# Second feed-forward of a fused attention block: remainders from GpSimd to VectorE, stores behind later loads, another order at entry and end

## The chip, the core and the metric

One core of a Trainium2 chip runs the whole kernel in one launch. The metric is the device time of a launch in microseconds (us). Five engines work side by side, each on its own list of instructions in order, and meet at semaphores: TensorE (PE in the profile) with its weight loads (PEld), VectorE (DVE), ScalarE (ACT), GpSimd (POOL), and SyncE (SP), which issues all loads and stores.

## What is computed

Clustered attention over 2 sequences of 768 rows and 8 heads, a first feed-forward with a mixing step, and a second feed-forward. The change touches the second one and the seam in front of it:

```python
def _moe_ref(x, U, V, w_ch1, w_ch2):
    u = x + (x.transpose(0, 2, 1) @ U @ V).transpose(0, 2, 1)
    return u + np.maximum(u @ w_ch1, 0.0) @ w_ch2        # 512 -> 2048 -> 512

def _moe2_ref(x, w_in, conv_w, w_out):                   # 512 -> 1024 -> 512
    h = np.maximum(x @ w_in, 0.0)
    hp = pad(h, 1 row of zeros on either side)
    conv_out = sum(conv_w[k] * hp[:, k:k + 768, :] for k in range(3))
    gate = 1.0 / (1.0 + np.exp(-conv_out))
    return h * gate @ w_out
```

## The kernel before, in words

**Products in two parts.** Every float32 operand of a product is split into a rounded part (hi, type fp32r) and the remainder (lo = value - hi), and a product is three matmuls: hi·hi, hi·lo, lo·hi. So each weight tile needs a ScalarE cast (hi) and a subtraction (lo), and so does each tile of hidden values.

**Tiles.** A feed-forward runs over tiles of 128 hidden features. The first one has 16 tiles per sequence, the second 8. The list `SECTIONS` counts them all as e; the second feed-forward begins at e = BASE and has N2 = 16 tiles, n = 0 to 15, the first 8 for sequence 0. For each tile TensorE does an up product (`up`, L1172: 24 matmuls of 128x384 into PSUM banks 6 and 7, which all tiles share) and a down product (in the first feed-forward L1211, over four groups j of 128 output features; in the second L1223: 18 matmuls of 128x512 into banks 0 to 5, summed over the 8 tiles of a sequence). Weight A of a tile is for up, weight B for down.

**One tile n of the second feed-forward.** ScalarE: relu out of PSUM into `h_pad` (L707), middle tap times h (L713). VectorE: the two outer taps (`convolve`, two passes, L997 and L1003). ScalarE: sigmoid into `gate`, in two halves (`open_gate`, L723). VectorE: h times gate in halves (L1014, first part of `gate_and_split`). ScalarE: rounds it into the hidden tile's hi (`high_gated`, L730). VectorE: the hidden tile's remainder (L1019, second part of `gate_and_split`). ScalarE also casts weight A of tile n + 2 (`high_A`, L630) and weight B of tile n (`high_B`, L636); their remainders are `low_A` (L501) and `low_B` (L506), on GpSimd. Gate and split of tile n run one tile late, behind the convolution of tile n + 1, save for tile 0.

**Between the two feed-forwards.** The result of sequence 1 stands in PSUM when the second feed-forward begins. VectorE adds the low part of the input to it (`total_up`, L1039, four pieces), the high part is added by `add_high` (L516), the sum is rounded by ScalarE (`high_total`, L734) and its remainder taken by `low_total` (L521). For sequence 1 these stand among the second feed-forward's tiles: GpSimd does two of the eight pieces (four `add_high`, then four `low_total`) per tile in tiles 1 to 4 of its list. They are needed by up 8. `total_up` empties the banks that down 0 overwrites; `down` waits for it bank by bank (`opened`).

**Order.** Each engine's order is written out by hand. TensorE: up 0, the last down of the first feed-forward, up 1, then up n + 2 and down n by turns; at the end up 14, two banks of down 12, up 15, the rest of down 12, down 13, 14 and 15. An up waits for the relu of the tile before (`freed`) and for `low_A`; a down for the hidden tile's remainder and for `low_B`. SyncE: for each tile the load of A (waits for `low_A` of tile n - 2), the three taps (wait for a convolution), the load of B (waits for `low_B` of tile n - 2). The result of sequence 0 is copied out of PSUM at n = 9 (`take_out`, ScalarE L769 and VectorE L1048 by turns, three banks each) and stored by SyncE (L378) in six stores of 256 KB, behind the loads of A for tiles 10 and 11 and ahead of the loads of B 10, B 11 and A 12.

**Names in the trace.** Buffers are reused, so the trace shows older names: q_A and k_A are the hidden tile's hi and lo, q_B and k_B weight B's hi and lo, qk_scaled the gated tile, probs the middle tap and the half-done convolution, x the sum `total` and the output tiles.

Of the kernel before, what the change touches and what calls it, by code (L numbers as in the profile page):

```python
# [26 lines left out]
F32 = mybir.dt.float32  # L27
F32R = mybir.dt.float32r
BF16 = mybir.dt.bfloat16
ALU = mybir.AluOpType  # L30
# [8 lines left out]
def build(nc, q_T, k_T, v, centroids, U, V, w_ch1, w_ch2, w_in, conv_w, w_out, out):  # L39
# [4 lines left out]
    NT = S // P  # L44
# [22 lines left out]
    with ctx:  # L67
# [224 lines left out]
        def _(sp):  # L292
# [61 lines left out]
            def load_A(f, e, par, mlp, wait=True):  # L354
                if wait:
                    sp.wait_ge(wA_lo_done, e - 1)
                    sp.sem_inc(passed_sp, 1)
                sp.dma_start(rawA[par][:], (w1_tiles if mlp == 1 else win_tiles)[f]).then_inc(rawA_loaded[par], 16)
# [7 lines left out]
            def load_taps(f, n, par):  # L366
                if n >= 2:
                    sp.wait_ge(conv_done, n - 1)
                sp.dma_start(conv_sb[par][:], conv_tiles[f]).then_inc(taps_loaded[par], 16)
# [4 lines left out]

            def store(b):
                for i in range(NT):
                    sp.wait_ge(out_dve if i % 2 else out_act, b * (NT // 2) + i // 2 + 1)
                    sp.dma_start(out[b, i * P:(i + 1) * P, :], out_sb[:, i, :]).then_inc(stored, 16)  # L378
# [3 lines left out]
            for at, tiles, b, mlp in SECTIONS[:B]:  # L382
                with sp.Fori(0 if at else 1, tiles // 2) as g:
                    for par in range(2):
                        load_both(2 * g + par, at + 2 * g + par, par, mlp)
            for n in [n for n in range(N2) if n not in (FF2 + 2, FF2 + 3)]:
                f = n % FF2
                load_A(f, BASE + n, n % 2, 2)
                load_taps(f, n, n % 2)
                load_B(f, BASE + n, n % 2, 2)  # L390
                if n == FF2 + 1:
                    for m in (n + 1, n + 2):
                        load_A(m % FF2, BASE + m, m % 2, 2)
                        load_taps(m % FF2, m, m % 2)
                    store(0)
                    for m in (n + 1, n + 2):
                        load_B(m % FF2, BASE + m, m % 2, 2)
            store(B - 1)
# [4 lines left out]
        def _(pool):  # L403
# [130 lines left out]
            for at, tiles, b, mlp in SECTIONS[:B]:  # L534
# [10 lines left out]
                if at + tiles < BASE:  # L545
                    tile(at + tiles, 0, mlp)
            for n in range(N2):
                tile(BASE + n, n % 2, 2, tail=n + 2 >= N2)
                if 1 <= n <= SPREAD:
                    spread_sums(n - 1, B - 1)  # L550


        @block.scalar
        def _(act):
# [216 lines left out]
            for n in range(N2):  # L771
                e, last = BASE + n, n == N2 - 1
                front(n, halved=last)
                if n >= 2:
                    open_gate(n - 1)
                if n + 2 < N2:
                    high_A(e + 2, e // 2 + 1, n % 2)
                if n >= 2:
                    high_gated(n - 1)
                if n == FF2 + 1:  # L780
                    take_out(0)
                if last:
                    open_gate(n, halved=True)
                high_B(e, e // 2, n % 2)
                if n == 0:
                    open_gate(0)
                    high_gated(0)
                if 2 <= n <= 1 + KT // 2:
                    for j in (2 * n - 4, 2 * n - 3):
                        high_total(B - 1, j)  # L790
# [5 lines left out]
        def _(dve):  # L796
# [253 lines left out]
            for at, tiles, b, mlp in SECTIONS[:B]:  # L1050
                with dve.Fori(0, tiles // 2 - 1) as g:
                    tile(at + 2 * g + 1, 1)
                    tile(at + 2 * g + 2, 0)
                tile(at + tiles - 1, 1)
                if at + tiles < BASE:
                    tile(at + tiles, 0)
                    total_up(b, at + tiles)
            for n in range(N2):
                convolve(n, halved=n == N2 - 1)
                if n == 0:  # L1060
                    total_up(B - 1, BASE)
                    gate_and_split(0)
                if n >= 2:
                    gate_and_split(n - 1)
                if n == FF2 + 1:
                    take_out(0)
            gate_and_split(N2 - 1)
            take_out(B - 1)
# [3 lines left out]
        def _(pe):  # L1072
# [122 lines left out]

            def down(e, par, mlp, first=False, before=None, tiles=range(NT), closing=False):
                pe.wait_ge(wB_lo_done, e + 1)
# [4 lines left out]
                if mlp == 1:  # L1202
                    for j in range(KT):
                        lo = j * S
# [11 lines left out]
                else:  # L1216
                    for t in tiles:
# [7 lines left out]
                        if closing and t < NT - 1:  # L1225
                            last.then_inc(out_ready, 1)
                if mlp == 1 or tiles[-1] == NT - 1:
                    last.then_inc(down_done, 1)
# [113 lines left out]
            for s, (at, tiles, b, mlp) in enumerate(SECTIONS[:B]):  # L1342
# [11 lines left out]
                up(at + tiles, 0, nb)  # L1354
                down(at + tiles - 1, 1, mlp)

# [10 lines left out]

            mlp_now[0] = 2
            up2(1)
            for n in range(N2 - 4):  # L1370
                up2(n + 2)
                down2(n)
            up2(N2 - 2)
            down2(N2 - 4, tiles=range(2))
            up2(N2 - 1)
            down2(N2 - 4, tiles=range(2, NT))
            for n in range(N2 - 3, N2):
                down2(n)

# [33 lines left out]
```

## Time and profile before

| | us |
|---|---|
| median of 3 runs | 714.59 |
| lowest and highest run | 713.58, 716.31 |
| the profiled execution | 716.08 |
| its span, first to last instruction | 714.2 |
| TensorE busy | 684.2 |
| VectorE, ScalarE, GpSimd busy | 368.9, 358.9, 282.9 |

The profile is of one execution. Its span is 1.9 us shorter than its time. Busy times of different engines lie beside each other and don't add up. The trace counts in us from the first instruction; the second feed-forward begins at about 552 and ends at 714.

### The profile page before, as it was taken

To read this page: it belongs to the slowest core of one execution; us is meant where nothing else is said; L and a number is where in the kernel's file an instruction comes from. 1 tells how busy PE (TensorE), PEld (TensorE's weight loads), DVE (VectorE), ACT (ScalarE), POOL (GpSimd) and SP (SyncE) were. 2 spreads that over 40 slices of the span, in tenths; PEclk is the share of its full clock that TensorE was granted. 3 is DMA by queue.
4 is the path that set the end of the run, shared out by engine and by line. 5 is a ranking of instruction groups with operands and counts; after the bars stand their busy time and mean duration, and the time that the engine had idled before them with its cause. 6 is when DMAs were issued, how large, how long until landed. Compare 5 with 4: busy or idle time off the path is not lost. (4 is left out here: it accounts for less than half of the span.)

```text
span 714.2 us, 12999 instructions
## 1 busy us (share of the span) xinstructions
PE 684.2 (96%) x4292; PEld 634.0 (89%) x4292; DVE 368.9 (52%) x691; ACT 358.9 (50%) x730; POOL 282.9 (40%) x270
## 2 busy tenths in 40 slices
PE   4999999999999999999999999999999898997996
PEld 3899999999999999999999999999999887896984
DVE  4788888888888877311111122111111667766454
ACT  3788877888887775322222222222222455555442
POOL 6545455444545201222233326722332378332220
PEclk9999999999999999999999999999999999998998
DMA  7754444555443400121122122211212212114102
GB/s 193 176 130 112 118 116 122 148 137 135 110 116 94 121 17 16 30 86 61 59 59 59 59 67 77 64 59 59 59 59 59 60 59 61 60 44 163 58 17 89
DMA packets 36545, 60.46 MB, mean 85 GB/s; under 512 B 8032, under 2 KB 14400, under 8 KB 36512
## 3 DMA queue, kind: packets, MB, share of 16 engines
q1 hardware_dynamic: 36512, 60.04, 30.2%
q8 instruction: 18, 0.29, 0.2%
q14 instruction: 15, 0.12, 0.1%
HBM read 36.53 MB, written 4.62 MB: 58 GB/s over the span
## 5 line engine op out<-in xcount | busy, mean ns | idle before, releaser
L501 POOL TENSOR_TENSOR wA_lo<-rawA,wA_hi 128x512 fp32r<-128x512 f32 x48 | 66.8, 1392 | 258.1 <-ACT wA_hi L630 258.1
L986 DVE SCALAR_TENSOR_TENSOR k_A<-psum,q_A 128x768 fp32r<-128x768 f32 x31 | 29.7, 958 | 217.7 <-ACT q_A L697 217.7
L1172 PE MATMUL psum<-act_hi,wA_hi 128*128 128x384 f32 x384 | 128.6, 335 | 2.3 <-ACT h_pad L707 2.3
L1172 PE MATMUL psum<-act_hi,wA_lo 128*128 128x384 f32 x384 | 128.5, 335 | 0.0
L1172 PE MATMUL psum<-act_lo,wA_hi 128*128 128x384 f32 x384 | 128.4, 334 | 0.0
L697 ACT ACTIVATE q_A<-psum 128x768 fp32r<-128x768 f32 x31 | 25.2, 812 | 190.9 <-PE psum L1172 190.9
L858 DVE TENSOR_REDUCE neg_max<-psum 128x1 f32<-128x768 f32 x96 | 91.7, 955 | 35.1 <-PE psum L1110 34.2
L869 DVE TENSOR_TENSOR probs_T_lo<-psum,probs_T_hi 128x384 fp32r<-128x384 f32 x192 | 101.4, 546 | 2.8 <-ACT probs_T_hi L591 2.6
L581 ACT ACTIVATE probs<-psum,neg_max 128x768 f32<-128x768 f32 x96 | 87.8, 914 | 1.0 <-DVE neg_max L858 0.8
L1211 PE MATMUL psum<-k_A,q_B 128*128 128x512 f32 (+1 forms) x256 | 86.7, 339 | 0.0
L1211 PE MATMUL psum<-q_A,q_B 128*128 128x512 f32 (+1 forms) x256 | 86.3, 337 | 0.0
L1211 PE MATMUL psum<-q_A,k_B 128*128 128x512 f32 (+1 forms) x256 | 86.3, 337 | 0.0
L1120 PE MATMUL psum<-identity,probs 128*128 128x128 f32 x576 | 83.8, 279 | 0.2 <-DVE probs_T_lo L869 0.2
L506 POOL TENSOR_TENSOR k_B<-rawB,q_B 128x512 fp32r<-128x512 f32 x48 | 65.0, 1355 | 35.2 <-ACT q_B L636 35.0
L1172 PEld LDWEIGHTS psum<-act_hi,wA_hi 128*128 128x128 f32 x384 | 72.1, 188 | 4.7 <-issue 2.6
L1138 PE MATMUL psum<-probs_T_hi,v_parts 128*128 128x256 f32 x288 | 74.6, 296 | 0.5 <-DVE x L905 0.5
L1172 PEld LDWEIGHTS psum<-act_lo,wA_hi 128*128 128x128 f32 x384 | 72.1, 188 | 2.0
L1108 PE MATMUL psum<-k_A,q_A 128*128 128x512 f32 x192 | 70.8, 369 | 1.8 <-ACT q_B L663 1.2
L1172 PEld LDWEIGHTS psum<-act_hi,wA_lo 128*128 128x128 f32 x384 | 72.1, 188 | 0.0
L591 ACT CAST probs_T_hi<-psum 128x384 fp32r<-128x384 f32 x96 | 45.9, 479 | 49.2 <-PE psum L1120 48.7
L1138 PE MATMUL psum<-probs_T_lo,v_parts 128*128 128x256 f32 x288 | 70.5, 281 | 0.0
L1120 PEld LDWEIGHTS psum<-identity,probs 128*128 128x128 f32 x576 | 64.5, 142 | 6.3 <-DVE probs_T_lo L869 2.8
(117 smaller groups left out, 1343.0 us busy)
## 6 DMA issues: line engine op xcount, KB each, us to landing
rawA<-in_moe_w_ch SPq DMA_DIRECT2D x32, 256.0 KB, 2.8
rawB<-in_moe_w_ch SPq DMA_DIRECT2D x32, 256.0 KB, 2.6
k_A<-qk_hi SPq DMA_DIRECT2D x32, 192.0 KB, 4.1
rawA<-in_moe_w_in SPq DMA_DIRECT2D x16, 256.0 KB, 2.9
rawB<-in_moe_w_out SPq DMA_DIRECT2D x16, 256.0 KB, 2.7
qk_raw<-in_q SPq DMA_DIRECT2D x16, 192.0 KB, 3.4
qk_raw<-in_k SPq DMA_DIRECT2D x16, 192.0 KB, 3.5
v_raw<-in_v SPq DMA_DIRECT2D x16, 192.0 KB, 2.4
```

Source lines behind the costliest of these rows:

```text
L501: pool.tensor_tensor(wA_lo[par][:], rawA[par][:], wA_hi[par][:].bitcast(F32), ALU.subtract).then_inc(wA_lo_done, 1)
L506: pool.tensor_tensor(wB_lo[par][:], rawB[par][:], wB_hi[par][:].bitcast(F32), ALU.subtract).then_inc(wB_lo_done, 1)
L581: nc.scalar.activation(probs[s][:], psum[:, s * 2 * BANK:s * 2 * BANK + S], ACT.Exp, bias=neg_max[:, i % 4:i % 4 + 1], scale=1.0, accum_ou ...
L591: nc.scalar.copy(dst[:, 0:HT, :], bank(4, HT * P).rearrange("p (t n) -> p t n", t=HT)).then_inc(hi_a, 1)
L858: nc.vector.tensor_reduce(neg_max[:, i % 4:i % 4 + 1], psum[:, s:s + S], AX.X, ALU.max, negate=True).then_inc(maxed, 1)
L869: nc.vector.tensor_tensor(lo[:, t0:t1, cols], bank(b, (t1 - t0) * P).rearrange("p (t n) -> p t n", n=P), hi[:, t0:t1, cols].bitcast(F32), ...
L986: nc.vector.scalar_tensor_tensor(halves(hid_lo[par][:]), hidden, 0.0, halves(hid_hi[par][:].bitcast(F32)), ALU.max, ALU.subtract).then_inc ...
L1108: nc.tensor.matmul(psum[:, s + lo:s + hi], q_A[par][:, t * P:(t + 1) * P], k_A[par][:, lo:hi], start=True, stop=False)
L1120: last = nc.tensor.transpose(psum[:, at:at + P], probs[i % 2][:, t * P:(t + 1) * P], identity[:])
L1138: last = nc.tensor.matmul(bank(6, PAIR), v_parts[par][:, t, :, :].rearrange("p a d -> p (a d)"), part[slot][:, t, :], start=(t == 0 and i ...
L1172: last = nc.tensor.matmul(o, w[par][:, c, :], a[:, b, c, cols], start=(c == 0 and i == 0), stop=(c == KT - 1 and i == 2))
L1211: last = nc.tensor.matmul(psum[:, lo:hi], w[par][:, j * P:(j + 1) * P], a[par][:, lo - j * S:hi - j * S], start=(first and i == 0 and lo % ...
```

## The change

In the second feed-forward GpSimd has nothing left to do: `low_A`, `low_B`, `add_high` and `low_total` become VectorE instructions (128x512 and 128x768 with two inputs in SBUF, as before). VectorE's list waits once for GpSimd's last two. Per tile it then has convolution n, gate and split of n - 1, `low_A` of n + 2, `low_B` of n, and in tiles 2 to 5 two of the eight sums or remainders behind them. `total_up` goes from behind convolution 0 to behind convolution 1. ScalarE's `high_total` comes one tile later; at n = 0 `open_gate` goes ahead of `high_B`; tile 14's gate and split no longer wait for tile 15's convolution. TensorE does the last down of the first feed-forward in two halves, around up 1, and up and down by turns to the end. SyncE loads in plain order and issues two stores of sequence 0 behind each of the loads of B 12, 13 and 14.

```diff
@@ SyncE
-            def store(b):
-                for i in range(NT):
+            def store(b, rows=range(NT)):
+                for i in rows:
...
-            for n in [n for n in range(N2) if n not in (FF2 + 2, FF2 + 3)]:
+            for n in range(N2):
                 f = n % FF2
                 load_A(f, BASE + n, n % 2, 2)
                 load_taps(f, n, n % 2)
                 load_B(f, BASE + n, n % 2, 2)
-                if n == FF2 + 1:
-                    for m in (n + 1, n + 2):
-                        load_A(m % FF2, BASE + m, m % 2, 2)
-                        load_taps(m % FF2, m, m % 2)
-                    store(0)
-                    for m in (n + 1, n + 2):
-                        load_B(m % FF2, BASE + m, m % 2, 2)
+                if FF2 + 4 <= n < FF2 + 4 + NT // 2:
+                    store(0, range(2 * (n - FF2 - 4), 2 * (n - FF2 - 3)))
             store(B - 1)
@@ GpSimd
-            for n in range(N2):
-                tile(BASE + n, n % 2, 2, tail=n + 2 >= N2)
-                if 1 <= n <= SPREAD:
-                    spread_sums(n - 1, B - 1)
@@ ScalarE
                 front(n, halved=last)
-                if n >= 2:
+                if 1 < n < N2 - 1:
                     open_gate(n - 1)
                 if n + 2 < N2:
                     high_A(e + 2, e // 2 + 1, n % 2)
-                if n >= 2:
+                if 1 < n < N2 - 1:
                     high_gated(n - 1)
+                if n in (0, N2 - 2):
+                    open_gate(n)
                 if n == FF2 + 1:
                     take_out(0)
                 if last:
                     open_gate(n, halved=True)
                 high_B(e, e // 2, n % 2)
-                if n == 0:
-                    open_gate(0)
-                    high_gated(0)
-                if 2 <= n <= 1 + KT // 2:
-                    for j in (2 * n - 4, 2 * n - 3):
+                if n in (0, N2 - 2):
+                    high_gated(n)
+                if 3 <= n <= 2 + KT // 2:
+                    for j in (2 * n - 6, 2 * n - 5):
                         high_total(B - 1, j)
@@ VectorE
+            def low_A(e, par):
+                dve.wait_ge(wA_hi_done, e + 1)
+                nc.vector.tensor_tensor(wA_lo[par][:], rawA[par][:], wA_hi[par][:].bitcast(F32),
+                                        ALU.subtract).then_inc(wA_lo_done, 1)
+
+            def low_B(e, par):
+                dve.wait_ge(wB_hi_done, e + 1)
+                nc.vector.tensor_tensor(wB_lo[par][:], rawB[par][:], wB_hi[par][:].bitcast(F32),
+                                        ALU.subtract).then_inc(wB_lo_done, 1)
+
+            def add_high(b, j):
+                dve.wait_ge(acc_read, b * KT + j + 1)
+                nc.vector.tensor_tensor(total[:, j, :], total[:, j, :], act_hi[:, b, j, :].bitcast(F32),
+                                        ALU.add).then_inc(totalled, 1)
+
+            def low_total(b, j):
+                dve.wait_ge(total_hi, b * KT + j + 1)
+                nc.vector.tensor_tensor(act_lo[:, b, j, :], total[:, j, :], act_hi[:, b, j, :].bitcast(F32),
+                                        ALU.subtract).then_inc(total_lo, 1)
+
+            dve.wait_ge(wA_lo_done, BASE + 2)
+            dve.wait_ge(wB_lo_done, BASE)
             for n in range(N2):
                 convolve(n, halved=n == N2 - 1)
-                if n == 0:
+                if n == 1:
                     total_up(B - 1, BASE)
-                    gate_and_split(0)
-                if n >= 2:
+                if 1 < n < N2 - 1:
                     gate_and_split(n - 1)
+                if n + 2 < N2:
+                    low_A(BASE + n + 2, n % 2)
                 if n == FF2 + 1:
                     take_out(0)
+                low_B(BASE + n, n % 2)
+                if n in (0, N2 - 2):
+                    gate_and_split(n)
+                if 2 <= n <= 1 + KT // 2:
+                    for j in (2 * n - 4, 2 * n - 3):
+                        add_high(B - 1, j)
+                if 4 <= n <= 3 + KT // 2:
+                    for j in (2 * n - 8, 2 * n - 7):
+                        low_total(B - 1, j)
@@ TensorE (down takes rows, and counts as done with its last row and last bank)
-                down(at + tiles - 1, 1, mlp)
+                if nmlp == 1:
+                    down(at + tiles - 1, 1, mlp)
...
             mlp_now[0] = 2
+            down(BASE - 1, 1, 1, rows=range(KT // 2))
             up2(1)
-            for n in range(N2 - 4):
+            down(BASE - 1, 1, 1, rows=range(KT // 2, KT))
+            for n in range(N2 - 2):
                 up2(n + 2)
                 down2(n)
-            up2(N2 - 2)
-            down2(N2 - 4, tiles=range(2))
-            up2(N2 - 1)
-            down2(N2 - 4, tiles=range(2, NT))
-            for n in range(N2 - 3, N2):
-                down2(n)
+            down2(N2 - 2)
+            down2(N2 - 1)
```

## Rows read from the trace of the kernel before

**Rows 1.** Page, busy time by engine: us, share of the span, instructions.

```profile
PE 684.2 (96%) x4292; PEld 634.0 (89%) x4292; DVE 368.9 (52%) x691; ACT 358.9 (50%) x730; POOL 282.9 (40%) x270
```

**Rows 2.** Waits of TensorE from 480 us on: total us, times, longest.

```profile
PE psum L1223 <- DVE k_A L1019: 12.2, 5, 4.2
```

**Rows 3.** Timeline of TensorE: start, us, line, operation, [idle before, released by].

```profile
560.44 0.34 PE L1172 MATMUL psum<-act_hi,wA_hi 128*128 128x384 f32 x1
...
567.09 0.41 PE L1172 MATMUL psum<-act_hi,wA_hi 128*128 128x384 f32 x1 [2.33 <-ACT h_pad L707]
...
580.74 0.47 PE L1223 MATMUL psum<-q_B,q_A 128*128 128x512 f32 x1 [0.92 <-DVE k_A L1019]
...
601.22 0.47 PE L1223 MATMUL psum<-q_B,q_A 128*128 128x512 f32 x1 [1.81 <-DVE k_A L1019]
...
638.99 0.33 PE L1172 MATMUL psum<-act_hi,wA_hi 128*128 128x384 f32 x1
...
647.29 0.33 PE L1172 MATMUL psum<-act_hi,wA_hi 128*128 128x384 f32 x1
...
655.80 0.76 PE L1223 MATMUL psum<-q_B,q_A 128*128 128x512 f32 x1 [4.19 <-DVE k_A L1019]
...
662.54 0.34 PE L1172 MATMUL psum<-act_hi,wA_hi 128*128 128x384 f32 x1
...
689.07 0.40 PE L1223 MATMUL psum<-q_B,q_A 128*128 128x512 f32 x1
...
699.71 0.77 PE L1223 MATMUL psum<-q_B,q_A 128*128 128x512 f32 x1 [3.63 <-DVE k_A L1019]
```

**Rows 4.** Windows: stretch, length, busy by engine, granted clock, DMA share, GB/s.

```profile
656.00:658.00 2.00, 2.00 (x5) 1.59 (x6) 1.96 (x3) 0.25 (x1) 0.00 (x0) 0.50 0.84 245
...
700.00:702.00 2.00, 2.00 (x6) 1.52 (x6) 1.76 (x3) 1.12 (x3) 1.57 (x1) 0.50 0.00 0
```

**Rows 5.** Chain of work that ended last, in order of time: start, us, what.

```profile
695.57 0.62 DVE conv_all L1003
...
699.71 11.19 PE psum L1223 x36
```

**Rows 6.** Timeline of VectorE, columns as in rows 3.

```profile
559.37 1.93 DVE L1003 SCALAR_TENSOR_TENSOR conv_all<-h_pad,conv_sb,probs 128x768 f32<-128x768 f32 x1
561.22 3.54 DVE L1039 TENSOR_TENSOR x<-psum,act_lo 128x768 f32<-128x768 f32 x4
...
608.39 1.03 DVE L1019 TENSOR_TENSOR k_A<-qk_scaled,q_A 128x384 fp32r<-128x384 f32 x2 [0.24 <-ACT q_A L730]
...
612.67 1.02 DVE L1003 SCALAR_TENSOR_TENSOR conv_all<-h_pad,conv_sb,probs 128x768 f32<-128x768 f32 x1
613.61 1.02 DVE L1014 TENSOR_TENSOR qk_scaled<-h_pad,gate 128x384 f32<-128x384 f32 x2
```

**Rows 7.** Timeline of GpSimd.

```profile
560.44 2.01 POOL L506 TENSOR_TENSOR k_B<-rawB,q_B 128x512 fp32r<-128x512 f32 x1
...
570.14 2.00 POOL L506 TENSOR_TENSOR k_B<-rawB,q_B 128x512 fp32r<-128x512 f32 x1
```

**Rows 8.** Timeline of ScalarE.

```profile
565.31 0.93 ACT L730 CAST q_A<-qk_scaled 128x384 fp32r<-128x384 f32 x2 [3.04 <-DVE qk_scaled L1014]
566.14 0.81 ACT L707 ACTIVATE h_pad<-psum 128x768 f32<-128x768 f32 x1
...
575.61 0.62 ACT L630 CAST wA_hi<-rawA 128x512 fp32r<-128x512 f32 x1 [1.39 <-DMA rawA<-in_moe_w_in]
...
651.74 0.62 ACT L630 CAST wA_hi<-rawA 128x512 fp32r<-128x512 f32 x1 [5.62 <-DMA rawA<-in_moe_w_in]
```

**Rows 9.** Timeline of SyncE's queue: start and time of the issues.

```profile
642.09 4.40 SPq L378 DMA_DIRECT2D out<-x  x6
...
647.90 0.35 SPq L358 DMA_DIRECT2D rawA<-in_moe_w_in  x1
```

**Rows 10.** Windows of one tile, columns as in rows 4.

```profile
595.00:605.40 10.40, 8.59 (x45) 7.54 (x44) 9.89 (x7) 5.28 (x9) 9.11 (x6) 1.00 0.19 52
```

More of the change, by code:

```diff
@@ L1194, in opened, with down @@
                     pe.wait_ge(out_dve if b % 2 else out_act, NT // 2 * before[2] + b // 2 + 1)
-            def down(e, par, mlp, first=False, before=None, tiles=range(NT), closing=False):
+            def down(e, par, mlp, first=False, before=None, tiles=range(NT), closing=False, rows=range(KT)):
                 pe.wait_ge(wB_lo_done, e + 1)
@@ L1202, in down @@
                 if mlp == 1:
-                    for j in range(KT):
+                    for j in rows:
                         lo = j * S
@@ L1226, in down @@
                             last.then_inc(out_ready, 1)
-                if mlp == 1 or tiles[-1] == NT - 1:
+                if rows[-1] == KT - 1 and tiles[-1] == NT - 1:
                     last.then_inc(down_done, 1)
```

## The prediction, made before the change was run

> **What bounds the kernel now.** I read the page first: TensorE is busy for 96% of the span [rows 1], so only its idle time and its slow stretches can be won or lost. The list of waits then says where it waits: almost all of its waiting behind another engine is for the rounded remainder of the hidden tile in the second feed-forward, five waits and 12.2 us [rows 2]. The timeline of TensorE gives each place. One tile there is an up product and a down product, 8.30 us together with no gap (from one up start, 638.99, to the next, 647.29), so 4.15 us each [rows 3]. Against that pace there are three losses:
> - Entry. From the start of up 1 (560.44) to the start of down 3 (601.22) lie 40.78 us, but five ups and three downs are 33.2 us of work: 7.6 us lost, in four gaps of 0.9 to 2.3 us, three of them in rows 3 [rows 3]. A last gap of about 0.3 us follows at tile 5.
> - Middle. Up 11 starts at 647.29 and should be followed by down 9 at 651.45; it comes at 655.80, 4.35 us late, and lasts until 662.54, 6.74 us instead of 4.15 [rows 3]. The granted clock shows why: 0.50 after that gap, which is the 1.2 GHz level [rows 4]. Loss 4.35 + 2.6 = 6.95 us.
> - End. Thirty matmuls from 689.07 are 6.9 us; the last 36 should start at 695.97 and start at 699.71, 3.74 us late [rows 3]. They take 11.19 us in the chain of what ended last [rows 5], 8.4 us at full pace, with the granted clock again at 0.50 behind the gap [rows 4]. Loss 3.74 + 2.7 = 6.5 us.
>
> Together 7.6 + 0.3 + 6.95 + 6.5 = 21.3 us. No more than that can come from this stage. The 2.3 us gap did not lower the clock, gaps of 3.6 and 4.2 us did.
>
> **The price of the moved work.** GpSimd's two remainders per tile (128x512) go to VectorE, and in tiles 2 to 5 two sums or remainders of 128x768 each. The trace has none of them on VectorE. The nearest row is a two-input VectorE pass over 128x768 with GpSimd idle: 1.02 us [rows 6]. That makes 1.02 us for a wide one and, by columns, 0.68 us for a narrow one. From below a narrow one costs 0.51 us (a 128x384 half, two in 1.02) [rows 6]. From above take the same convolution pass while GpSimd works beside it, 1.93 us [rows 6, 7]: 1.29 us for a narrow one and 1.93 for a wide one. I take 0.68 and 1.02, because GpSimd is then empty for the whole stage.
>
> VectorE's tile is then two convolution passes (2.04), two gating halves (1.02), two remainder halves (1.03 behind a 0.24 wait) [rows 6], and 1.36 for the new narrow ones: 5.7 us, with two wide ones 7.7 us, against 8.3. The order matters more than the sum. The convolution starts some 1.9 us after an up ends (the relu, 0.81 [rows 8], and the middle tap, much the same). The hidden remainder of the tile before stands ahead of the moved work and is done at 1.9 + 4.3 = 6.2 us; TensorE wants it at 8.3. The moved work is done at 9.6 us, the next convolution wants VectorE at 10.2. It is hidden by 0.6 us in tiles 2 to 5; uncovered it would cost 3.4 us a tile there. What is removed with GpSimd's work is the stretching: the 1.93 us pass at the entry goes back to 1.02.
>
> **Entry.** The first half of the last down of the first feed-forward goes ahead of up 1, the other half behind it. The work is unchanged, so up 2 could start at 560.44 + 4.15 = 564.6, and started at 567.09 [rows 3] because its ScalarE relu sat behind tile 0's gating, and that behind the four PSUM sums, 3.54 us [rows 6]. The sums move behind convolution 1. New chain: convolution 0 ends at 559.37 + 1.02 = 560.4 [rows 6], gate 0.93 (priced as the two half casts [rows 8]), weight cast 0.62 [rows 8], its remainder 0.68, first gating half 0.51, two half casts 0.93 less an overlap of 0.1: relu 1 starts at 564.0. Up 2 followed the relu's start by 0.95 us (566.14, 567.09) [rows 3, 8], so it starts at 564.95: 0.35 lost instead of 2.5. The sums now stand behind relu, tap and convolution of tile 1, at 567.8 to 571.35; down 0, at 569.1, needs the first by then (568.7) and the last for its fifth bank at 571.9, so they cost nothing, with 0.3 to 0.5 us in hand.
> Tile 2 is the tight one. The sums push remainder B of tile 1 to 572.55 (572.14 before [rows 7]). SyncE queues the load of weight A of tile 4 behind that, and ScalarE reaches its cast 3.46 us later (570.14 + 2.00 to 575.61) [rows 7, 8]: 576.0. The cast of the gated tile waits behind it on ScalarE, so the hidden remainder is done 0.5 + 0.6 + 1.03 later, at 578.2. TensorE is free at 577.4: 0.9 us lost. Tile 3 comes out 1.1 us early and tile 4 1.6 us early. Entry: down 3 starts at 595.0 instead of 601.22, a gain of 6.2, and 0.3 for the later gap: **6.5 us**.
>
> **Middle.** Before, six stores (4.40 us of issue) stand ahead of the load of A 12, which is issued at 647.90 and reaches ScalarE's cast only at 651.74 after a 5.6 us wait [rows 8, 9]. Now that load goes ahead of all stores. It still waits for remainder B of tile 9, which stands behind VectorE's take-out of the result, some 9.2 us after up 9; 3.46 us later is 4.4 us after up 10. Cast, gated cast and remainder end at 6.5 to 6.7 us, needed at 8.3: hidden by 1.6 us. The stores go two at a time behind loads B 12, 13 and 14, and so ahead of A 13, 14 and 15. Two issues (4.40 / 6 x 2 = 1.5 us) plus up to 1 us of data put these casts at 4.2 to 5.2 us, still done by 7.1. Gain **6.95 us**, the clock's part included since no gap is left.
>
> **End.** Tile 14's gate no longer waits for up 15, so down 14 has its remainder about 1.4 us after up 15, wanted at 8.3 (down 13 fills the first 4.15). Tile 15: ScalarE is free 0.55 us after up 15; relu 0.81, half tap 0.61, four half passes of 0.62 [rows 5], second gate half 0.5, weight cast 0.62, its remainder 0.68, half gating, half cast, half remainder 0.5 each and some 0.3 us of handovers: 8.1 us, wanted at 8.3. Cover 0.2 us. Gain **6.5 us**.
>
> **Sum.** 6.5 + 6.95 + 6.5 = 20 us. The profiled execution took 716.08 us with a span of 714.2, 1.5 us over the median of the runs; 716.1 - 20 = 696.1 there, 714.6 - 20 = **694.6 us** as a median.
>
> **Rivals.**
> A. One of the three places stays stalled, by load latency or a cover of 0.2 to 0.6 us that doesn't hold. The best candidate is the middle: A 12 still waits for a VectorE that must first empty three banks, and three casts now follow stores. One place is worth 6.5 to 7 us: 701.4 us. For it speaks the 5.6 us wait behind the stores [rows 8, 9]; against it that only two are in front now.
> B. VectorE becomes the bound in tiles 2 to 5, its slow passes being its own and not GpSimd's doing. With the upper prices a tile there is 4.3 + 2 x 1.29 + 2 x 1.93 = 10.8 us, 2.5 over the pace, four times: 704.6 us. For it speaks that VectorE is already busy for 9.89 of 10.4 us in one tile [rows 10]; against it that the same pass takes 1.02 us wherever GpSimd rests [rows 6].
> The Trainium skill, "Perfetto Trace Analysis", section "Optimizing Scalar/DVE Operations", says that a saturated VectorE may be relieved onto ScalarE or even GpSimd, the reverse of this change. By that rule the time is B's. The same section warns that those two share a read port, so that moving work between them might not help; the two lengths of the convolution pass lean to the warning, hence B's small chance.
> C. Slower. Load, ScalarE cast and VectorE remainders now form one loop: remainder B of a tile lets the load of A three tiles on start, and that cast stands ahead of the hidden tile that VectorE must split before its next remainder B. By rows it is 3.46 + 0.5 + 0.6 + 1.03 + 1.36 = 6.95 us, under 8.3. It is slower than before only when the load part exceeds 3.46 + 1.35 + 20/13 = 6.35 us in every tile; at 7 us the 13 tiles add 28 us: 723 us. One load did take longer, that behind the six stores [rows 8]; none that had no store ahead of it came near.
> D. The gaps only move: each later tile loses what the earlier ones won, since the waits follow from the tiles' own chains. Then 714 us. Against it: tiles 8 to 10 already run without a gap [rows 3].
>
> **Chances.** Forecast 0.75, A 0.13, B 0.06, D 0.03, C 0.03. The best case is all 21.3 us and a median 1 us low: 692.5. A lies inside up to 702; B, C and D, 0.12, are left out. 0.5% (3.6 us) is about what a measurement tells from no change: faster 0.94 (forecast, A, B), same 0.03 (D), slower 0.03 (C).
>
> **What would show it.** GpSimd empty behind the first feed-forward; every convolution pass near 1.02 us; new remainders near 0.68 us; TensorE's gaps 0.35 us at up 2 and 0.9 us at down 1, nothing at downs 2, 3, 9 and 15; the granted clock at full in the last 60 us. Wrong would be a wait for ScalarE's cast of weight A in every tile (C), VectorE without idle time in tiles 2 to 5 (B), or a gap over 3 us with a clock of 0.50 behind it (A).

## The result, and the profile after

The changed kernel takes 696.86 us (median of 4 runs, 696.56 to 697.45) against 714.41 us of before, run beside it: a ratio of 0.9752, 95% interval 0.9731 to 0.9772. That is 2.3 us over the 694.6 us forecast and inside its range. The profiled execution has a span of 695.1 us, where the 714.2 us of before less the 20 us of the sum make 694.2.

The lines that answer to those of before come first: the page's busy times and its row of granted clocks (40 slices, tenths of full speed), with the same row of the kernel before under it, then all waits of TensorE behind 480 us in the changed kernel.

```profile
PE 678.0 (98%) x4292; PEld 630.6 (91%) x4292; DVE 368.1 (53%) x729; ACT 359.1 (52%) x730; POOL 220.2 (32%) x232
...
PEclk9999999999999999999999999999999999999999
```

```profile
PEclk9999999999999999999999999999999999998998
```

```profile
PE psum L1247 <- DVE k_A L1011: 1.7, 2, 1.1
PE psum L1196 <- ACT h_pad L698: 0.3, 1, 0.3
```

TensorE waits 2.0 us in the second feed-forward, where the hidden remainder alone cost it 12.2 us [rows 2], and the clock no longer falls in any slice. GpSimd lost 63 us of work, yet VectorE, which took over that work, is not busier (368.1 against 368.9): what it gained in instructions it lost in stretching. From 550 us on its new instructions take 27.8 us, and those that it had before (convolution, gating, hidden remainder) take 65.7 us instead of 91.5.

Next the timeline of TensorE in the changed kernel, all three places where it waits and the start of down 3 (595.03):

```profile
565.09 0.41 PE L1196 MATMUL psum<-act_hi,wA_hi 128*128 128x384 f32 x1 [0.28 <-ACT h_pad L698]
...
578.36 0.47 PE L1247 MATMUL psum<-q_B,q_A 128*128 128x512 f32 x1 [0.56 <-DVE k_A L1011]
...
595.03 0.40 PE L1247 MATMUL psum<-q_B,q_A 128*128 128x512 f32 x1
...
671.03 0.47 PE L1247 MATMUL psum<-q_B,q_A 128*128 128x512 f32 x1 [1.13 <-DVE k_A L1011]
```

Up 2 and down 1 wait where the forecast put them (0.35 and 0.9 us). The wait at 671.03 it did not have. It is ahead of down 12, the down product behind up 14; the expectations below call this place down 13. And VectorE's timeline in a tile with moved work:

```profile
593.59 0.68 DVE L1057 TENSOR_TENSOR k_B<-rawB,q_B 128x512 fp32r<-128x512 f32 x1
594.19 1.82 DVE L1067 TENSOR_TENSOR act_lo<-x,act_hi 128x768 fp32r<-128x768 f32 x2
597.10 1.02 DVE L989 SCALAR_TENSOR_TENSOR probs<-h_pad,conv_sb,probs 128x768 f32<-128x768 f32 x1 [1.09 <-ACT probs L704]
598.15 1.02 DVE L995 SCALAR_TENSOR_TENSOR conv_all<-h_pad,conv_sb,probs 128x768 f32<-128x768 f32 x1
599.09 1.02 DVE L1006 TENSOR_TENSOR qk_scaled<-h_pad,gate 128x384 f32<-128x384 f32 x2
```

The narrow remainder costs 0.68 us as priced, and two wide ones 1.82, under the 2.04 priced. Both convolution passes are at 1.02 us, and VectorE idles 1.09 us ahead of them. Behind the moved work of tiles 3, 4 and 5 it idles 0.53, 1.09 and 1.09 us, so the cover held there. Behind that of tile 2, which came late, it does not idle, and convolution 3 starts 1.3 us after its middle tap was ready; down 2 and down 3 still have no gap.

### The profile page after: what moved, and what is told of

Its sections match the earlier page's. It is cut to its first block and busy times, and to the rows that moved or that the text cites. A ratio compares the mean times of both kernels' runs of the same rounds, so it can differ in the third digit from the quotient of the medians.

```text
span 695.1 us, 13000 instructions
## 1 busy us (share of the span) xinstructions
PE 678.0 (98%) x4292; PEld 630.6 (91%) x4292; DVE 368.1 (53%) x729; ACT 359.1 (52%) x730; POOL 220.2 (32%) x232
## 5 line engine op out<-in xcount | busy, mean ns | idle before, releaser
L496 POOL TENSOR_TENSOR wA_lo<-rawA,wA_hi 128x512 fp32r<-128x512 f32 x34 | 44.4, 1307 | 206.6 <-ACT wA_hi L621 206.6
L1134 PE MATMUL psum<-k_B,q_B 80*128 80x512 f32 x192 | 62.8, 347 | 0.0
```

The lines of the kernel that those rows point to most:

```text
L496: pool.tensor_tensor(wA_lo[par][:], rawA[par][:], wA_hi[par][:].bitcast(F32), ALU.subtract).then_inc(wA_lo_done, 1)
L1134: last = nc.tensor.matmul(psum[:, s + lo:s + hi], q_B[par][:, t * P:(t + 1) * P], k_B[par][:, lo:hi], start=False, stop=True)
```

## The experiments

The runs below differ in their kernel of before by about 1 us (medians 714.41 to 715.67), so ratios are compared. Their intervals reach 0.002 to 0.003 to either side, 1.2 to 2.1 us; smaller differences are read from the traces alone, one execution each. Part of a difference in span can lie ahead of the second feed-forward. So the length of the stage itself is given too, from TensorE's timeline, first matmul of up 0 to end of the last matmul: 158.8 us before, 139.7 in the changed kernel.

### The stores alone

The changed kernel with SyncE's order of before:

```diff
...
-                if FF2 + 4 <= n < FF2 + 4 + NT // 2:
-                    store(0, range(2 * (n - FF2 - 4), 2 * (n - FF2 - 3)))
+                if n == FF2 + 1:
...
+                    store(0)
...
```

> The changed kernel (696.9 us) with SyncE's order of before: six stores at once, ahead of the loads of B 10, B 11 and A 12; all else as changed. My account (the middle loss was the stores' place alone): the cast of A 12 comes some 4 us late again, down 9 starts 3.7 us late with the granted clock at 0.50 behind it (6.3 us), and the 1.1 us gap at down 13 goes, because no store stands before A 15: 702 us (701 to 704). Rival (the moved work or the end order made the middle gain, or the transfers are hidden anyway): 695.7 to 697 us and no gap at down 9.

Measured: 0.9773 (0.9746 to 0.9800), 699.47 us. That is 698.2 on the scale of the change's 696.9, between the two expectations; as a time it can't be told from the change, whose 0.9752 lies inside the interval. The span is 697.1, 2.0 us over the change, but 0.7 of it lies ahead of the stage, which is 1.3 us longer. The timelines of ScalarE, VectorE and TensorE in this run, from the cast of A 12 to down 9:

```profile
645.45 0.62 ACT L626 CAST wA_hi<-rawA 128x512 fp32r<-128x512 f32 x1 [5.30 <-DMA rawA<-in_moe_w_in]
```

```profile
646.58 1.03 DVE L1016 TENSOR_TENSOR k_A<-qk_scaled,q_A 128x384 fp32r<-128x384 f32 x2 [4.22 <-ACT q_A L726]
```

```profile
647.76 0.47 PE L1252 MATMUL psum<-q_B,q_A 128*128 128x512 f32 x1 [2.01 <-DVE k_A L1016]
```

The load is as late as before (5.3 us of waiting, 5.6 in [rows 8]), but down 9 follows the cast's start by 2.3 us. In the kernel before it followed by 4.1 us (651.74 to 655.80 [rows 3, 8]). Rows of the kernel before that the prediction had not used, the timelines of GpSimd and of VectorE behind that cast, tell why:

```profile
652.43 1.27 POOL L501 TENSOR_TENSOR wA_lo<-rawA,wA_hi 128x512 fp32r<-128x512 f32 x1 [7.51 <-ACT wA_hi L630]
653.78 1.47 POOL L506 TENSOR_TENSOR k_B<-rawB,q_B 128x512 fp32r<-128x512 f32 x1
```

```profile
652.87 2.79 DVE L1019 TENSOR_TENSOR k_A<-qk_scaled,q_A 128x384 fp32r<-128x384 f32 x2 [4.53 <-ACT q_A L730]
```

The late cast released GpSimd's remainder and, by way of the hidden tile's cast behind it, VectorE's within half a microsecond, and VectorE's took 2.79 us instead of 1.03. So the stores' place made about 2 us of the 4.2 us gap and the meeting with GpSimd 1.8; the rest is a cast that comes 0.4 us sooner after up 11 here. At down 9 only both together gave a gap behind which the clock fell.

### GpSimd alone, and GpSimd with the stores

The changed kernel with the remainders and sums left on GpSimd; then that with the stores of before as well:

```diff
@@ GpSimd
+            for n in range(N2):
+                tile(BASE + n, n % 2, 2, tail=n + 2 >= N2)
+                if 2 <= n <= 1 + SPREAD:
+                    spread_sums(n - 2, B - 1)
@@ VectorE
-                    low_A(BASE + n + 2, n % 2)
...
-                low_B(BASE + n, n % 2)
...
```

> The changed kernel, but the remainders and sums stay on GpSimd; entry, stores and end as changed. My account (GpSimd beside VectorE stretches VectorE's two-input passes): convolution passes of 1.9 to 2.5 us in tiles 1 to 5 again, gaps of 1 to 2 us at downs 1 to 3, 3 to 5 us in all: 700 to 702 us. Rival (the order alone made the gain): 696.9 us or up to 1 us less, since VectorE has 1.4 us less to do per tile and the load of A doesn't wait behind it.

Measured: 0.9850 (0.9829 to 0.9871), 704.99 us; span 702.5 and stage both 7.4 us over the change. The direction is mine, the size more than I gave it. Its waits of TensorE, the timeline of VectorE beside GpSimd from down 1 on, and that of TensorE at down 3 and up 6:

```profile
PE psum L1220 <- DVE k_A L1015: 6.7, 8, 1.8
```

```profile
575.40 2.82 DVE L1015 TENSOR_TENSOR k_A<-qk_scaled,q_A 128x384 fp32r<-128x384 f32 x2 [1.58 <-ACT q_A L725]
579.10 1.64 DVE L993 SCALAR_TENSOR_TENSOR probs<-h_pad,conv_sb,probs 128x768 f32<-128x768 f32 x1 [0.89 <-ACT probs L708]
580.78 2.48 DVE L999 SCALAR_TENSOR_TENSOR conv_all<-h_pad,conv_sb,probs 128x768 f32<-128x768 f32 x1
```

```profile
597.43 0.47 PE L1220 MATMUL psum<-q_B,q_A 128*128 128x512 f32 x1 [1.82 <-DVE k_A L1015]
...
603.23 0.34 PE L1169 MATMUL psum<-act_hi,wA_hi 128*128 128x384 f32 x1
```

Eight gaps, in the last tiles too, where I had expected VectorE's spare time to cover the stretching: there the casts behind the stores come late and the remainder is stretched on top. The gaps are 4.7 us more than in the changed kernel. Part of what is left is a slow stretch that I had not expected: behind the 1.82 us gap the granted clock is at 0.50 (from 600 to 602 us), and down 3 takes 5.80 us instead of 4.15. That the order alone made the gain is refuted.

> The changed kernel with both the moved work kept on GpSimd and the stores where they were before; entry and end as changed. GpSimd kept alone gave 0.985, the stores put back alone 0.2% over the change. If the two are independent: 0.985 + 0.002 = 0.987 (706 us). My account by now (they meet at one place: the late cast of A 12 releases GpSimd's and VectorE's instructions at the same moment, so the late hidden remainder is stretched too, and the gap grows from 2 us to 4 us, long enough for the clock to fall): a gap of some 4 us at down 9, 0.50 behind it, 4 us over GpSimd kept alone: 0.991 (0.989 to 0.993).

Measured: 0.9875 (0.9845 to 0.9905), 707.56 us. As a time this doesn't decide: it is the value of independence, and its interval reaches into the other. The trace, of the slowest of the four runs, has the mechanism: down 9 waits 3.94 us, the longest of eight waits, with the granted clock at 0.50 behind it (the waits of TensorE, and a window with columns as in [rows 4]):

```profile
PE psum L1225 <- DVE k_A L1020: 10.9, 8, 3.9
```

```profile
656.00:658.00 2.00, 2.00 (x6) 1.63 (x5) 1.77 (x3) 0.07 (x1) 0.00 (x0) 0.50 0.65 245
```

The other gaps of GpSimd's kernel behind the stores (0.8, 0.3 and 1.5 us) shrink to one of 1.1 us when the stores go back. In the traces the two parts cost more together than apart: the stage is 11.6 us over the change, where GpSimd alone makes 7.4 and the stores alone 1.3. The medians, 8.8 us by ratio against 7.0 and 1.5, don't show this beyond their intervals.

### The move alone

The kernel before, with only the moved work on VectorE (the sums and their remainders in tiles 1 to 4, where GpSimd had them, and not in 2 to 5):

```diff
...
                 if n >= 2:
                     gate_and_split(n - 1)
+                if n + 2 < N2:
+                    low_A(BASE + n + 2, n % 2)
                 if n == FF2 + 1:
                     take_out(0)
+                low_B(BASE + n, n % 2)
...
```

> The kernel of before with only the moved work (remainders and sums on VectorE, at the places the change gives them); entry, stores and end as before. With the run that put the stores back alone in mind, my account is: the gaps at downs 1 to 3 go (5 us with the shorter one at up 2), at down 9 a gap near 2 us without a fall of the clock (4.8 us gained), the end stays at 3.6 us with the clock at 0.50: 10.4 us less than before, ratio 0.985 (0.983 to 0.988). Rival (three independent places, as the prediction had it): the middle's 7 us stay, 5 us less than before, ratio 0.993.

Measured: 0.9863 (0.9832 to 0.9893), 706.13 us: as I expected by then, and not the 0.993 of three independent places. TensorE's timeline at up 2 and down 9:

```profile
567.58 0.69 PE L1199 MATMUL psum<-act_hi,wA_hi 128*128 128x384 f32 x1 [2.27 <-DVE wA_lo L1056]
...
650.72 0.47 PE L1250 MATMUL psum<-q_B,q_A 128*128 128x512 f32 x1 [2.45 <-DVE k_A L1015]
```

Downs 1 to 3 have no gap, and down 9's is 2.45 us with full clock behind it. But up 2 still waits as long, where I had expected a shorter gap: remainder A of tile 2 is now VectorE's and stands behind the four sums and the gating. The clock is at 0.50 behind that wait, as it was not in the kernel before. So the move needs the new entry to pay in full.

### The end and the entry

The changed kernel with the end of before, then with the entry of before:

```diff
@@ TensorE, end (and tile 14 gated behind tile 15's convolution)
...
+            up2(N2 - 2)
+            down2(N2 - 4, tiles=range(2))
+            up2(N2 - 1)
+            down2(N2 - 4, tiles=range(2, NT))
...
@@ TensorE, entry (and total_up behind convolution 0)
-            down(BASE - 1, 1, 1, rows=range(KT // 2))
+            down(BASE - 1, 1, 1)
             up2(1)
-            down(BASE - 1, 1, 1, rows=range(KT // 2, KT))
```

> The changed kernel with the end of before: two banks of down 12, up 15, the rest of down 12, then downs 13, 14, 15, and tile 14 gated behind tile 15's convolution. My account: a gap of 3 to 4 us ahead of down 14 or 15 and the clock at 0.50 behind it, 6.3 us, less the 1.1 us gap at down 13, which this order covers: 702 us (701 to 704). Rival (the end gap came from GpSimd's stretching of VectorE and went with it): 696 to 697 us.

Measured: 0.9817 (0.9794 to 0.9840), 702.36 us; the stage is 5.1 us longer than the change's. The gap of 3.63 us is back to the hundredth [rows 3], with GpSimd idle, so it is the order's alone (TensorE's and that of tile 14's gating, which were put back together); the clock is at 0.50 behind it again (TensorE's timeline, then a window):

```profile
685.73 0.76 PE L1247 MATMUL psum<-q_B,q_A 128*128 128x512 f32 x1 [3.63 <-DVE k_A L1011]
```

```profile
686.00:688.00 2.00, 2.00 (x6) 1.52 (x6) 1.63 (x3) 0.72 (x3) 0.00 (x0) 0.50 0.00 0
```

> The changed kernel with the last down of the first feed-forward whole ahead of up 1, and the four PSUM sums behind convolution 0 again; all else as changed. My account: up 2 starts about 2.8 us later (the relu of tile 1 behind sums and gate of tile 0), the 0.6 us gap at down 1 goes: 699.1 us (698.3 to 700). Rival (VectorE without GpSimd beside it is fast enough for either order): 696.5 to 697.3 us.

Measured: 0.9795 (0.9773 to 0.9817), 700.94 us; 0.9795 of the 714.41 us is 699.8 us, inside the range given. The trace is of the fastest of the four runs, with a span of 697.5 us and a stage 2.7 us longer than the change's. Up 2 waits 2.96 us for the relu (TensorE's timeline, then a window):

```profile
567.46 0.41 PE L1196 MATMUL psum<-act_hi,wA_hi 128*128 128x384 f32 x1 [2.96 <-ACT h_pad L698]
```

```profile
568.00:570.00 2.00, 2.00 (x8) 2.00 (x7) 1.59 (x2) 1.48 (x3) 0.00 (x0) 0.50 0.01 4
```

The mechanism holds, and the gap at down 1 is gone. That the size holds too is partly luck: the fall of the clock behind up 2, some 1.7 us, was not expected, nor that the wait at down 12 would shrink from 1.13 to 0.34 us.

### What stretches VectorE

The changed kernel with idle GpSimd work beside it, which nothing waits for: two subtractions per tile that read SBUF (the edit below), or at the same place four `memset` fills of 128x768 that only write.

```diff
...
+                pool.wait_ge(mid_done, n + 1)
...
+                    pool.tensor_tensor(qk_raw[i][:, 0:BANK], spare[:, 0:BANK], spare[:, 448:448 + BANK],
+                                       ALU.subtract).then_inc(pool_chain, 1)
```

> The changed kernel with idle work on GpSimd: in each tile of the second feed-forward, from the middle tap on, two subtractions of 128x512 with both inputs in SBUF, on buffers that nobody uses any more; nothing waits for them. My account (a VectorE pass with two SBUF inputs and a GpSimd pass that reads SBUF hold each other up): the two convolution passes grow from 0.97 us to 1.3 us or more on the mean, and the time by 0 to 4 us, most of it in tiles 2 to 5, where VectorE has 0.6 us of cover. Rival (VectorE was stretched by something else that the change moved too, such as the order): 0.97 us and the same time.

> The same with GpSimd instructions that only write: four fills of 128x768 per tile, some 3 us of GpSimd time in each, at the same place. My account (it is the reading that meets VectorE's second input): convolution passes at 0.97 us, the time as changed, ratio 0.975. Rival (any GpSimd work on SBUF stretches VectorE): passes of 1.3 us or more and the time as with the subtractions.

VectorE's convolution passes and GpSimd's idle work, by line, first with the reads, then with the fills:

```profile
L996 DVE SCALAR_TENSOR_TENSOR probs<-h_pad,conv_sb,probs 128x768 f32<-128x768 f32 (+1 forms) x17 | 33.2, 1950 | 15.1 <-ACT probs L711 14.9
L1002 DVE SCALAR_TENSOR_TENSOR conv_all<-h_pad,conv_sb,probs 128x768 f32<-128x768 f32 (+1 forms) x17 | 28.4, 1668 | 0.6
L547 POOL TENSOR_TENSOR qk_raw<-U_turn 128x512 f32<-128x512 f32 x32 | 50.8, 1588 | 93.9 <-ACT probs L711 92.6
```

```profile
L1000 DVE SCALAR_TENSOR_TENSOR conv_all<-h_pad,conv_sb,probs 128x768 f32<-128x768 f32 (+1 forms) x17 | 16.5, 972 | 0.6
L994 DVE SCALAR_TENSOR_TENSOR probs<-h_pad,conv_sb,probs 128x768 f32<-128x768 f32 (+1 forms) x17 | 16.5, 970 | 29.5 <-ACT probs L709 29.3
L546 POOL MEMSET qk_raw<- 128x768 f32 x64 | 47.5, 742 | 83.8 <-ACT probs L709 81.1
```

With the reads the passes last 1.95 and 1.67 us on the mean and the kernel takes 712.83 us (0.9966, 0.9948 to 0.9983): GpSimd work that nobody waits for gives back 15 us, most of the gain. The mechanism was expected, the size was not: I had put it at 0 to 4 us. The stretch lies in the chain from relu to hidden remainder, and gaps open at up 2 (2.2 us), down 1 (2.5), between downs 3 and 12, and at down 15 (3.1), the three with a size given each with a slow stretch behind. With the fills, 47.5 us of GpSimd work, the passes stay at 0.97 us and the time at the change's (0.9734, 0.9708 to 0.9761). So it is the reading; whether one input read by GpSimd would do as much as the two here, no run shows.

The Trainium skill, "SBUF — State Buffer", section "Who interferes with whom", says that a VectorE instruction with two SBUF inputs contends with a GpSimd instruction that reads SBUF, and not with one that only writes. These two runs agree.

### The gap that was left, and a faster kernel

In the changed kernel, SyncE's issues (the load of B 14, two stores, the load of A 15), then ScalarE's cast of A 15:

```profile
661.97 0.33 SPq L364 DMA_DIRECT2D rawB<-in_moe_w_out  x1
662.35 0.91 SPq L378 DMA_DIRECT2D out<-x  x2
663.37 0.41 SPq L358 DMA_DIRECT2D rawA<-in_moe_w_in  x1
```

```profile
668.36 0.62 ACT L621 CAST wA_hi<-rawA 128x512 fp32r<-128x512 f32 x1 [4.07 <-DMA rawA<-in_moe_w_in]
```

The cast begins 5.0 us after the load's issue, and the hidden tile's cast, which doesn't need that load, stands behind it. VectorE's remainders B of tiles 10 to 13 show what this does from tile to tile:

```profile
643.84 0.69 DVE L1057 TENSOR_TENSOR k_B<-rawB,q_B 128x512 fp32r<-128x512 f32 x1
...
652.70 0.68 DVE L1057 TENSOR_TENSOR k_B<-rawB,q_B 128x512 fp32r<-128x512 f32 x1
...
661.20 0.68 DVE L1057 TENSOR_TENSOR k_B<-rawB,q_B 128x512 fp32r<-128x512 f32 x1
...
671.40 0.68 DVE L1057 TENSOR_TENSOR k_B<-rawB,q_B 128x512 fp32r<-128x512 f32 x1
```

They come 8.9, 8.5 and 10.2 us apart, against 8.3 us of TensorE's pace, so each turn falls further behind. Two edits against this: the stores between the load of A and the load of the taps, and ScalarE's cast of A behind the casts of the hidden tile.

```diff
                 load_A(f, BASE + n, n % 2, 2)
+                if FF2 + 4 <= n < FF2 + 4 + NT // 2:
+                    store(0, range(2 * (n - FF2 - 4), 2 * (n - FF2 - 3)))
                 load_taps(f, n, n % 2)
```

```diff
+                if 1 < n < N2 - 1:
+                    high_gated(n - 1)
                 if n + 2 < N2:
                     high_A(e + 2, e // 2 + 1, n % 2)
-                if 1 < n < N2 - 1:
-                    high_gated(n - 1)
```

> The changed kernel (ratio to before 0.9752), but each pair of stores is issued between the load of A and the load of the taps of tiles 12, 13 and 14, so no store stands right ahead of a load of A on SyncE's queue. My account (the 1.1 us gap at down 13 comes from the loads of A 13, 14, 15 being issued 1.4 us later behind two stores, in a loop of load, cast, hidden remainder and remainder B that then takes longer than a tile's 8.3 us): the gap at down 13 goes, the 0.6 us at down 1 stays: 1.0 us less, ratio 0.974. Rival (it is the stores' data beside the loads, wherever they are queued): the gap stays at 0.6 to 1.2 us and the time within 0.4 us.

> The changed kernel, but on ScalarE the cast of weight A of tile n + 2 goes behind the casts of the gated tile n - 1 instead of ahead of them; the stores stay. My account (the hidden remainder waits for a load it doesn't need): both gaps, 0.6 us at down 1 and 1.1 us at down 13, go: 1.6 us less, ratio 0.973. Rival (the late cast of A then holds up its remainder on VectorE, and that remainder B and the next load): the loads come later by the same 0.6 us and a gap of 0.5 us or more stays somewhere in tiles 12 to 15.

> Both edits together. If each removes what I say, the second adds nothing to the first at down 13: no gap but the 0.3 us at up 2, ratio 0.973 as with the cast's edit alone. Rival: the two remove different delays, then it is up to 1 us faster than either.

Measured: 0.9736 (0.9714 to 0.9758), 696.42 us; 0.9721 (0.9699 to 0.9743), 695.46 us; both 0.9720 (0.9698 to 0.9742), 695.05 us. With the stores moved, the gap at down 12 is gone and down 1 waits 0.6 us; with the cast moved, with or without the stores, one wait is left in the list of TensorE's waits for the whole stage (both edits):

```profile
PE psum L1196 <- ACT h_pad L698: 0.3, 1, 0.3
```

So the traces settle both as expected; the stage is 0.9, 1.8 and 1.8 us shorter than the change's. As times the intervals still overlap. Plain is only that all runs with the cast moved (694.75 to 695.80) lie under all five with the stores moved alone (696.05 to 696.71), and those with both edits (694.90 to 695.55) don't differ from those with the cast alone. The runs of the change (696.56 to 697.45) were taken beside another set of runs of before.

### The kernel before, once more

> The kernel of before, once more, for a second trace of it: the profiled execution was 1.5 us over the median of its runs. If the extra lies in the second feed-forward, the gaps or the slow stretches behind them differ here by 1 us or more; if not, they are the same within 0.3 us and the difference lies ahead of it or outside the span.

The second trace has the same waits:

```profile
PE psum L1223 <- DVE k_A L1019: 12.2, 5, 4.2
PE psum L1172 <- ACT h_pad L707: 2.3, 1, 2.3
```

Its time, 716.29 us, is again over the median of the runs beside it (715.20), and the stage is the same (158.8 us). So neither trace is of a faster run. But the mean granted clock, which is on record for each run, tells them apart. Of the 27 runs of before beside the experiments, the five at 0.995 take 713.06 to 714.15 us, and the fourteen at 0.988 to 0.990, where both profiled executions lie, 714.87 to 717.57. The faster runs thus spend less time at the lower clock; which slow stretch they lack stays open.

## Why the prediction was right, step by step

- **Price of the moved work.** 0.68 and 1.02 us forecast, 0.68 and 0.91 measured (two in 1.82), with the passes back at 1.02. Right, and the reason given (GpSimd's doing) is shown by the run with idle reads.
- **Entry.** Down 3 was to start at 595.0 instead of 601.22; it starts at 595.03. The single waits are 0.28 and 0.56 us for 0.35 and 0.9. Right; taking out the new entry alone makes the stage 2.7 us longer, a slow stretch included.
- **Middle.** The sum of 6.95 us came (no gap, no slow stretch), but the step "six stores (4.40 us of issue) stand ahead of the load of A 12" named one cause for what two made. The stores back alone open a gap of 2.0 us with the clock at full behind it; the rest was the hidden remainder stretched by GpSimd, 2.79 for 1.03 us, and the clock that fell behind the longer gap. That the sum came out all the same is luck as far as this step goes: the change takes away both causes.
- **End.** The gap and slow stretch went, by the order alone. The 0.2 us of cover at down 15 was gone to the hundredth: the remainder of tile 15 ends at 687.60, where down 15 starts. It held beside the wait at down 12; in the four runs with this order at the end and no wait there (the stores as before, and the three faster kernels) down 15 starts some 0.25 us late.
- **The stores two at a time.** The forecast "put these casts at 4.2 to 5.2 us, still done by 7.1": they came at 5.0, 5.2 and 6.7 us after the relu of tiles 11, 12 and 13 began. Each store pair delays a loop (load, cast, hidden remainder, remainder B, next load) that rival C had priced at 6.95 of 8.3 us. The stores put off the issue of the load by only 1.0 us (1.40 instead of 0.45 us behind the load of B), but then it took 3.7 to 5.0 us from its issue to the cast, where the load of A 12, with no store ahead of it, took 3.0. So the loop took 8.9, 8.5 and 10.2 us, and the delay carried from tile to tile and came out as 1.1 us at down 12. Moving either the stores or the cast out of that loop removes it.
- **From the profiled execution to the median.** In the profiled executions the gain is 19.1 us (716.08 to 696.93; spans 714.2 to 695.1), 0.9 under the 20 forecast, about what the gap at down 12 costs. Between medians it is 17.6 us. Subtracting 20 us from the median was the mis-sized term: both profiled executions of before lie 1.1 to 1.7 us over the medians beside them, at a mean clock of 0.990 where other runs have up to 0.995, and the changed kernel's doesn't (1.0 in all its runs). Part of the slow stretches in the sum is not lost in the faster runs of before.
- **Rivals.** A came in part, a load behind stores, with 1.1 us and not a whole place. B and D didn't come. C's loop did go over the pace, but in three tiles only. B took VectorE's 9.89 us of 10.4 [rows 10] for work of its own; here its busy time stayed the same when it took over what had kept GpSimd busy for 63 us. (In the warning from the Trainium skill that the prediction cites with B, "those two" are VectorE and GpSimd.)

Undone one at a time, the parts cost 7.0 us (GpSimd), 4.6 (end), 3.1 (entry) and 1.5 (stores) by their ratios over 0.9752, 16.2 us of 17.6 in sum; the last of these is not clear of the noise. By the length of the stage they cost 7.4, 5.1, 2.7 and 1.3 us, 16.5 of 19.1; the 2.9 us more that GpSimd and stores cost together than apart are about what is missing.

## What to carry to other kernels

When a gap ends at a late transfer, look also at what the late event releases on other engines: two passes that start together may stretch each other, and then one late load shows as two costs. An off-path engine can be the most expensive one if it reads the same memory beside the engine on the path. A wait for data that an instruction doesn't need, made only by the order of an engine's list, is worth a swap of two lines.

## What the runs showed of the hardware that was not expected

The length of a gap alone did not tell whether TensorE's clock fell, though one expectation above reasons so. At full clock behind them: 1.81 us at down 3 and 2.33 us at up 2 in the kernel before, 2.01 us at down 9 with the stores put back, 2.45 us at down 9 with the move alone. With the 1.2 GHz level behind them: 1.82 us at down 3 with GpSimd kept, 2.20 us at up 2 and 2.50 us at down 1 with the idle reads, 2.27 us at up 2 with the move alone, and 2.96 us there with the old entry. The windows behind up 2, first the move alone, then the kernel before:

```profile
568.00:570.00 2.00, 2.00 (x8) 2.00 (x8) 1.96 (x3) 0.00 (x0) 0.00 (x0) 0.50 0.35 55
```

```profile
568.00:570.00 2.00, 2.00 (x14) 2.00 (x13) 1.96 (x2) 1.00 (x2) 1.44 (x1) 1.00 0.00 0
```

Eight matmuls against fourteen in the same 2 us. What made the difference between 2.27 and 2.33 us, or 1.82 and 1.81, stays open. It need not lie in the kernel: of the four runs with the move alone, two have a mean clock of 0.993 (707.23 and 707.99 us, the traced one) and two 0.998 (704.05 and 705.03 us), which were not traced.

VectorE and GpSimd also lengthened each other: with the idle reads GpSimd's subtractions took 1.59 us on the mean, where a remainder of the same width takes 1.29 us while VectorE idles (at 550 us in the changed kernel), while VectorE's first convolution passes went from 0.97 to 1.95 us on the mean.
